# Convolution taps, routing and first weight split of a fused kernel: who does them, and in which step

### What is the reference?

```python
# x: (4, 3584, 192), weight: (8 heads, 7 taps), all float32
w = exp(weight - max) ; w = w / (w.sum(-1) + 1e-9)           # softmax over 7 taps
out = np.einsum('hk,bskhg->bshg', w, x_unf)                   # causal convolution, head h on its 24 columns
x = out.reshape(14336, 192)
# layer 1: rows with x @ w_skip > 0 go to the expert with the best gate score, out = x + gate * y
# layer 2: every row goes to one of 8 experts by cosine score, out = gate * y
h = np.maximum(xc[mask] @ w1[e], 0.0)                         # 192 -> 1024
y[mask] = gate_w[mask, None] * (h @ w2[e])                    # 1024 -> 192
```

### What was edited?

GpSimd builds the bands of heads 2 and 3 with 13 instructions (a product for each tap, and a sum for each tap after the first), on both heads at once, while VectorE builds the other six. Group 0 is routed one step earlier in group 1 (codes in step 0, bucket marks in step 1), and its places are counted in step 2 and not in 4. The first expert's first weight matrix is split at the end of group 5 (ScalarE in step 5, VectorE after step 6), the second in group 6 (ScalarE in step 2 as before, VectorE after step 6 and not in step 5). Register values that TensorE loads are bounded below by one more register instruction.

```diff
+    POOL_HEADS = 2
+        part_band = of_last[:, FREE:FREE + 2 * BAND].rearrange("p (h q) -> p h q", h=2)
+        def places_at(g):
+            return 2 if g == 1 else 4
...
             def look_ahead(j):
-                pe.reg_load(ready_of, info[0:1, 0, bass.ds(j, 1)])
+                pe.reg_load(ready_read, info[0:1, 0, bass.ds(j, 1)])
+                pe.reg_alu(ready_of, ready_read, 1, ALU.max)
...
@@ gpsimd @@
+            pool.wait_ge(c_tap, 1)
+            heads = slice(POOL_HEADS, POOL_HEADS + 2)
+            to = band0[:, heads, 0:BAND]
+            for k in range(K):
+                shifted = diag[:, k:k + BAND].unsqueeze(1).broadcast_to([P, 2, BAND])
+                tap = w_tap[:, heads, k:k + 1].broadcast_to([P, 2, BAND])
+                pool.tensor_tensor(to if k == 0 else part_band, shifted, tap, ALU.mult).then_inc(c_bandp, 1)
+                if k > 0:
+                    pool.wait_ge(c_bandp, 2 * k)
+                    pool.tensor_tensor(to, to, part_band, ALU.add).then_inc(c_bandp, 1)
+                    pool.wait_ge(c_bandp, 2 * k + 1)
@@ scalar @@
-                    if k == 2 and g > 0:
+                    if k == (1 if g == 1 else 2) and g > 0:
                         exponentials(g - 1)
+                    if g == WEIGHTS - 1 and k == STEPS - 2:
+                        act.wait_ge(w_raw, 16 * NW)
+                        split_high1(act, 0)
                     if g == WEIGHTS and k == 2:
-                        act.wait_ge(w_raw, 16 * NW)
-                        split_high(act, 0)
+                        split_high2(act, 0)
@@ vector @@
-            for h in range(0, H, 2):
+            for n, h in enumerate(h for h in range(0, H, 2) if h != POOL_HEADS):
...
-                    if k == 1 and g > 0:
+                    if k == (0 if g == 1 else 1) and g > 0:
                         mark_codes(g - 1, route)
-                    if k == 2 and g > 0:
+                    if k == (1 if g == 1 else 2) and g > 0:
                         mark_buckets(g - 1, route)
-                    if k == 4 and g > 0:
+                    if k == places_at(g) and g > 0:
...
-                    if g == WEIGHTS and k == 5:
+                    if g == WEIGHTS - 1 and k == STEPS:
                         split_low1(dve, 0, 0)
+                    if g == WEIGHTS and k == STEPS:
                         split_low2(dve, 0, 0)
@@ tensor @@
-                if h % 2 == 0:
-                    pe.wait_ge(c_band, (h + 2) * K)
+                if h == POOL_HEADS:
+                    pe.wait_ge(c_bandp, 2 * K - 1)
+                elif h % 2 == 0:
+                    pe.wait_ge(c_band, (h + 2 if h < POOL_HEADS else h) * K)
...
-                    if k == 4 and g > 0:
+                    if k == places_at(g) and g > 0:
                         positions(g - 1)
```

More of the change, by code:

```diff
@@ L138, in conv_attention_two_moe_layers @@
         xrow = [sb(f"xrow{i}", [P, GT, ROW]) for i in range(XR)]
-        assert DIAG + H * K + H * 2 * P <= GT * ROW
+        FREE = DIAG + H * K + H * 2 * P
+        assert FREE + 2 * BAND <= GT * ROW
         of_last = xrow[XR - 1][:, :, :].rearrange("p t r -> p (t r)")
@@ L283, in conv_attention_two_moe_layers @@
         c_band = sem("band_chain")
+        c_bandp = sem("band_chain_by_pool")
         c_copy = sem("band_copied")
@@ L1171, in first_layer_pe @@
             slot_of = pe.alloc_register("slot_of_0")
+            ready_read = pe.alloc_register("ready_read_0")
             def look_ahead(j):
-                pe.reg_load(ready_of, info[0:1, 0, bass.ds(j, 1)])
+                pe.reg_load(ready_read, info[0:1, 0, bass.ds(j, 1)])
+                pe.reg_alu(ready_of, ready_read, 1, ALU.max)
                 pe.reg_load(slot_of, info[0:1, 2, bass.ds(j, 1)])
@@ L1196, in first_layer_pe @@
             pairs_of = [pe.alloc_register(f"pairs_of_0_{k}") for k in range(3)]
+            pairs_read = pe.alloc_register("pairs_read_0")
             def tables(q):
@@ L1202, in tables @@
                 else:
-                    pe.reg_load(pairs_of[q - 1], n_half[0][0:1, q - 1:q])
+                    pe.reg_load(pairs_read, n_half[0][0:1, q - 1:q])
+                    pe.reg_alu(pairs_of[q - 1], pairs_read, 0, ALU.max)
             pe.wait_ge(L["x_low"], 1)
@@ L1290, in second_layer_pe @@
             pairs_of = [pe.alloc_register(f"pairs_of_{k}") for k in range(3)]
+            pairs_read = pe.alloc_register("pairs_read_1")
+            ready_read = pe.alloc_register("ready_read_1")
             def look_ahead(j):
-                pe.reg_load(ready_of, info[0:1, 0, bass.ds(j, 1)])
+                pe.reg_load(ready_read, info[0:1, 0, bass.ds(j, 1)])
+                pe.reg_alu(ready_of, ready_read, 1, ALU.max)
                 pe.reg_load(slot_of, info[0:1, 2, bass.ds(j, 1)])
@@ L1310, in second_layer_pe @@
                     if t + 1 == EARLY and q >= 1:
-                        pe.reg_load(pairs_of[q - 1], n_half[1][0:1, q - 1:q])
+                        pe.reg_load(pairs_read, n_half[1][0:1, q - 1:q])
+                        pe.reg_alu(pairs_of[q - 1], pairs_read, 0, ALU.max)
             skip = pe.snap(pairs_of[0], min_val=0, max_val=NPAIRS)
@@ L1359, in _ @@
             load_group(sp, 1)
-            sp.wait_ge(c_band, H * K)
+            sp.wait_ge(c_band, (H - 2) * K)
+            sp.wait_ge(c_bandp, 2 * K - 1)
             sp.wait_ge(c_const, NCONST)
@@ L1576, in _ @@
                         else:
-                            dve.wait_ge(c_band, h * K + 2 * (k - 1) + (u + 1))
+                            dve.wait_ge(c_band, 2 * n * K + 2 * (k - 1) + (u + 1))
                             dve.scalar_tensor_tensor(to, shifted, w_tap[:, h + u, k:k + 1], to, ALU.mult, ALU.add) \
```

### Where does the old version spend its time?

How to read it: one execution, slowest core, us unless ns; L and a number is a source line. 1 busy time by engine, 2 the same in 40 slices (tenths; PEclk the granted TensorE clock), 3 DMA queues, 4 the chain that set the end, 5 groups by cost and what they waited for, 6 DMA issues and landing times.

```text
span 1225.8 us, 28260 instructions
## 1 busy us (share of the span) xinstructions
PE 1130.0 (92%) x8172; PEld 1073.5 (88%) x8173; DVE 764.4 (62%) x2242; ACT 565.5 (46%) x1556; POOL 468.1 (38%) x592
## 2 busy tenths in 40 slices
PE   5987787688999999999987999999999999999996
PEld 3865566578999999999987999999999999999996
DVE  6543346557777877777757565665656556565553
ACT  3532223322443433433434565655556556565553
POOL 1165445541212212222123454444445445454443
PEclk9987676689999999999999999999999999999998
DMA  5443314261223223123222313131312214111111
GB/s 174 142 139 107 99 48 128 78 199 49 63 64 96 61 62 97 52 70 96 57 62 93 109 45 104 45 112 52 108 46 68 81 45 114 46 45 49 49 55 37
DMA packets 63798, 99.44 MB, mean 81 GB/s; under 512 B 10147, under 2 KB 49786, under 8 KB 63632
## 3 DMA queue, kind: packets, MB, share of 16 engines
q1 hardware_dynamic: 42000, 48.28, 13.7%
q0 software_dynamic: 21760, 50.69, 13.5%
HBM read 64.47 MB, written 34.97 MB: 81 GB/s over the span
## 4 chain that ended last, share of the span: by engine, by line
PE 72%; DVE 12%; issue 7%; another core or an unknown queue 3%; ACT 2%; DVEq 2%; DMA 1%; SPq 1%; POOL 0%; POOLq 0%; ACTq 0%
PE ph L1115 30%; PE py L1126 19%; PE py L1131 9%; PE ph L1715 3%; PE ph L1716 2%; DVE h_lo L872 2%; DVE xrow L1578 1%; PE pt L1104 1%; DVE w1s L440 1%; PE py L1745 1%; DVE y_sum L932 1%; PE py L1744 1%; DVE xT_b L1604 1%; PE py L1743 1%
## 5 line engine op out<-in xcount | busy, mean ns | idle before, releaser
L1126 PE MATMUL py<-w2s,h_hi 128*128 128x384 f32 x1472 | 446.5, 367 | 3.1 <-issue 3.0
L1115 PE MATMUL ph<-xa_hi,w1s 128*128 128x256 f32 x1472 | 388.3, 285 | 6.8 <-issue 6.5
L628 ACT ACTIVATE h_hi<-ph 128x512 fp32r<-128x512 f32 x368 | 217.8, 592 | 328.5 <-PE ph L1115 307.1
L1131 PE MATMUL py<-w2s,h_lo 128*128 128x192 f32 x1472 | 349.2, 257 | 7.3 <-DVE h_lo L872 5.3
L872 DVE SCALAR_TENSOR_TENSOR h_lo<-ph,h_hi 128x512 fp32r<-128x512 f32 x368 | 249.4, 689 | 139.1 <-ACT h_hi L628 119.5
L1115 PE MATMUL ph<-xb,w1s 128*128 128x256 f32 x1472 | 294.7, 281 | 0.0
L1131 PEld LDWEIGHTS py<-w2s,h_lo 128*128 128x128 f32 x1472 | 281.6, 193 | 8.2 <-issue 7.2
L1115 PEld LDWEIGHTS ph<-xa_hi,w1s 128*128 128x128 f32 x1472 | 279.4, 190 | 8.3 <-issue 8.2
L1126 PEld LDWEIGHTS py<-w2s,h_hi 128*128 128x128 f32 x1472 | 273.8, 191 | 6.2 <-issue 6.0
L1115 PEld LDWEIGHTS ph<-xb,w1s 128*128 128x128 f32 x1472 | 227.1, 190 | 0.0
L1115 PE MATMUL ph<-xa_lo,w1s 128*128 128x256 f32 x736 | 207.0, 281 | 0.0
(11 more groups left out here) (264 smaller groups left out, 1616.5 us busy)
## 6 DMA issues: line engine op xcount, KB each, us to landing
xg<-bucket_rows POOLq DMA_DIRECT2D x89, 202.0 KB, 2.7
w2raw<-in_moe_w SPq DMA_DIRECT2D x16, 768.0 KB
w1raw<-in_moe_w SPq DMA_DIRECT2D x16, 512.0 KB
w1raw<-in_moe_w SPq DMA_DIRECT2D x32, 256.0 KB
work<-in_x SPq DMA_DIRECT2D x4, 1440.0 KB
work<-in_x SPq DMA_DIRECT2D x4, 1344.0 KB
bucket_rows<-fill SPq DMA_DIRECT2D x24, 202.0 KB
xg_rest<-bucket_rows POOLq DMA_DIRECT2D x58, 64.0 KB, 2.6
```

The lines of the kernel that those rows point to most:

```text
L628: act.activation(h_hi[:, 2 * q:2 * q + 2, :], ph[q][:, :].rearrange("p (c t) -> p c t", c=2), ACT.Relu).then_inc(layers[l]["h_high"], 1)
L1115: ins = pe.matmul(to, w, v[:, :], start=n == 0, stop=n == len(parts) - 1)
L1126: return pe.matmul(py[s][:, 0:2 * D], h_hi[:, f, t], w2s[:, slot, f, :, :].rearrange("p c d -> p (c d)"), start=f == 0, stop=f == FC - 1)
L1131: return pe.matmul(py[s][:, 0:D], h_lo[:, f, t], w2s[:, slot, f, 0, :], start=False, stop=False)
```

### What were the times without the change?

| | before |
|---|---|
| time, median of 3 | 1155.2 us |
| span of the profiled execution | 1225.8 us |
| TensorE busy in it | 1130.0 us, 92% |
| VectorE busy | 764.4 us, 62% |
| ScalarE busy | 565.5 us, 46% |
| GpSimd busy | 468.1 us, 38% |

### What did the forecast say?

It took the bands to bound the start of the groups' part, TensorE waiting for each pair of heads, with most time in the expert layers. Sum: 1155.2 - 1.5 - 0 - 1.0, given as about 1152.9 us, range 1148.5 to 1158.5.

### Did it help?

New time over old: 1.0074, so slower.

The changed kernel takes 1166.55 us, the median of 6 runs (1162.76 to 1169.69), beside 1157.56 us for the kernel before in as many (1154.95 to 1160.28). The ratio is 1.0074, with a 95% interval of 1.0051 to 1.0098: it is slower by about 9 us (5.9 to 11.3 by the interval).

What follows compares the result with a forecast made beforehand.

Steps and rivals of the forecast that it cites:

- Bands by GpSimd: Start of the groups' part: VectorE done 3.6 us sooner, GpSimd at 11 to 17.5 us; 1.5 us gained.
- the way to the other side: Bands: GpSimd and VectorE hinder each other, GpSimd ends at 21 us or later, TensorE stalls in group 1; 1160 us.
- Routing group 0 earlier: Group 1: scatter of group 0 moves from 55.2 to about 52 or 53 us, but TensorE waits for marks; 0 taken.
- up to 3 us: Step 2 of group 1: TensorE's stall for bucket marks that come only about 1 us earlier.
- partly caught up: After step 2 of group 1: part of TensorE's stall of up to 3 us would be made good.
- An early start of group 0's scatter brings nothing: GpSimd's scatters: GpSimd later waits for addresses, so the early scatter alone brings little; 0 taken.
- Weight split: Group ends: VectorE's 4.0 us piece, during which TensorE stood, becomes 2.4 and 1.7 us, partly hidden; 1 us gained.
- Register bounds: TensorE's added register instructions are hidden behind matmuls; no term in the sum.

### Why was the prediction wrong?

The prediction was 1152.9 us, 2.3 us faster; its own terms (1155.2 less 1.5, 0 and 1.0) add up to 1152.7. The changed kernel took 1166.6 us for 1157.6. This outcome, 9 us slower, has two causes. GpSimd's work on the bands slowed VectorE at the start to less than half its pace. Counting group 0's places two steps earlier stalled TensorE for 3.8 us and left it at half clock behind the stall. The changed kernel with the bands built by VectorE again still lost 5.7 us, and with the routing as before 6.5.

Both reach the total through one place: GpSimd's queue of scatters, the indirect DMAs that write each block of 128 rows to its experts. It issues one in 1.29 us, 18 us for a group, and bounds the eight groups of the kernel before from group 0 on. The kernel before is read here from the profile of a kernel that adds the register bounds alone and takes the same time. In the changed kernel the queue starts at 57.6 and not 55.0 us and stands idle 6.7 us before group 1, so its last scatter goes out at 209.5 and not at 200.4 us, 9.1 us later. The first matmul of the expert layers comes 8.7 us later, beside 9.0 in the medians. No run made the scatters themselves shorter: that they set the pace is read from the missing gaps and from the delays that came through.

- **Bands by GpSimd: 1.5 us gained was forecast, 5.9 us lost was measured.** The prediction took VectorE to lose a quarter of its work and to keep its pace, so that it would be through at 18.0 us, and asked only when GpSimd would be. GpSimd's own pace was sized well (0.62 to 0.84 us an instruction, forecast 0.3 to 0.8), and it ended at 16.9 us, inside the 11 to 17.5 that was said. The step that failed is VectorE's pace: beside GpSimd its 12 instructions of the first pair took 8.5 us and not 3.3, so TensorE began at 17.2 and not 10.8 us, and VectorE was through with its six heads at 24.2 us. With the bands by GpSimd alone the kernel took 1163.0 us for 1155.7 (ratio 1.0051, 5.9 us). With all bands left to VectorE and GpSimd's instructions run beside it for nothing, the 12 took 8.8 us, and 3.3 once GpSimd had stopped. The prediction named this hindrance as the way to the other side and put it at 1160 us, but with GpSimd ending at 21 us or later; GpSimd was on time, and VectorE alone was late.
- **On the mechanism.** VectorE finished about one instruction for each one of GpSimd (0.71 us for 0.64 to 0.84, with 0.08 us between them), while GpSimd was just as fast alone. The Trainium skill, GPSIMD Engine Reference, section 1 (Specifications), says that GpSimd shares its SBUF interfaces with VectorE and contends with VectorE instructions that have two SBUF inputs. This trace agrees: the tap instructions read a band and a diagonal from there, and slowed down 2.6 times. The runs show two things beside it. VectorE pays and GpSimd hardly does. And 26 copies by GpSimd with one input still held VectorE to one instruction for each copy: 0.41 us and not 0.27, 1.5 times.
- **Routing group 0 earlier: 0 was forecast, 8.7 us lost was measured.** A stall of TensorE in step 2 of group 1, where it now waits for the bucket marks, was foreseen, "up to 3 us", and measured 3.8. The steps that failed are the price of what comes behind the stall and "partly caught up". The clock: after the stall the granted clock stood at 0.50 (1.2 GHz) for 13 us. With small matmuls in the stall it stayed at 1.00 and the loss was 3.8 us and not 8.7. And catching up had no place to happen: group 1's addresses had 2 us to spare before the queue ran dry, and came 10.3 us later than in the kernel before. With the count in step 3 the clock held and the time was that of the kernel before (1157.8 for 1157.7).
- **An early start of group 0's scatter brings nothing**, as was said: 1.6 us sooner at the start turned into idle time before group 1. The reason given, that GpSimd later waits for addresses, holds for the kernel with the earlier routing and not for the kernel before, where the queue never waits after its first scatter. The trace that the prediction was read from could not show this: it is of an execution 70 us longer than the timed ones, and GpSimd stands idle in it for 4.8 us or more before every group.
- **Weight split: 1 us gained was forecast, none was measured** (ratio 1.0001, interval 0.9981 to 1.0021). In one piece it made TensorE wait 4.0 us, but the scatters ran on without a gap in either form, and they set the pace.
- **Register bounds: nothing forecast, nothing measured** (1.0013, interval 0.9991 to 1.0036).
- **Why 5.9 and 8.7 us make 9 and not 15.** Both delay the same event, group 1's addresses. With the routing alone group 1's scatter began at 82.2 us, with both at 82.2 us as well: the bands brought TensorE to its stall 4.2 us later, but the half clock then lasted about 7 us, 2 of them inside the stall, and not 13. Whether the bands had a part in that is open. With the routing and the weight split and no bands by GpSimd the stall was the same 3.8 us, the half clock lasted about 10 us, and group 1's scatter began at 80.4. So its length differs between executions with the same stall, and each is known from one trace.

### What carries over to other kernels?

Work given to GpSimd beside VectorE is not free, even when GpSimd ends in time: count what VectorE's instructions cost while GpSimd runs, and if the whole chain waits for VectorE's first result, leave GpSimd idle there. Six instructions by ScalarE did not slow VectorE down, though they did not shorten the kernel either. Before an event is moved forward, look for the queue that it feeds and for its slack at the next item; starting a queue early is worth nothing if the second item comes late. And a stall of TensorE of a few microseconds can cost more in the clock behind it than in itself.

### What did the runs show of the hardware?

- VectorE's scalar_tensor_tensor on 128x134 float32 took 0.27 us alone or beside ScalarE, 0.40 to 0.42 us beside GpSimd's copies of 128x268 (0.41 us each), and 0.71 to 0.73 us beside GpSimd's tensor_tensor of 128x268 (0.63 to 0.88 us each). Its tensor_scalar, with one tensor input, went from 0.24 to 0.68 us beside the latter.
- GpSimd's tensor_tensor of that shape took 0.63 us for the product (both inputs broadcast) and 0.71 to 0.75 us for the sum, with VectorE busy or not; only the first sum beside VectorE took longer, 0.84 to 0.88 us.
- GpSimd's indirect scatters of 128 rows went out one in 1.28 to 1.29 us back to back, 0.97 us busy and 0.30 between.
- TensorE's granted clock fell to 0.50 in three kernels with a stall of 3.8 us, before which it was 1.00, at the stall's end in one and 2 us before it in another, and came back after 13.6, 10 and 7 us, though TensorE was busy from the stall's end on. A wait of the same length filled with matmuls of 128 columns left it at 1.00.
